# Two attention heads tile by tile in turn, their products with V in the two column halves of TensorE

### What does this kernel compute?

```python
# q, k, v: (4, 8, 576, 64)
scores = scale * np.matmul(q, k.transpose(0, 1, 3, 2))
thresh = np.max(scores, axis=-1, keepdims=True) - tau
scores = np.where(scores >= thresh, scores, -1000000000.0)
scores = scores - np.max(scores, axis=-1, keepdims=True)
attn = np.exp(scores)
attn = attn / (np.sum(attn, axis=-1, keepdims=True) + 1e-09)
attn_out = np.matmul(attn, v)
x = np.ascontiguousarray(attn_out.transpose(0, 2, 1, 3)).reshape(B * S, H * D)   # 2304 x 512
# experts: w1 (8, 512, 1024), w2 (8, 1024, 512)
noisy_logits = x @ w_gate + np.log1p(np.exp(x @ w_noise)) * noise
top2 = np.argpartition(-noisy_logits, 2, axis=1)[:, :2]      # weights top2_w by softmax
out[mask] += top2_w[mask, k, None] * (np.maximum(x[mask] @ w1[e], 0.0) @ w2[e])
# dense: w_in (512, 2048), w_out (2048, 512)
h = out @ w_in
result = np.where(h > 0.0, h, np.exp(np.minimum(h, 0.0)) - 1.0) @ w_out
```

### Which lines change?

The tiles of two heads alternate: turn at takes head 2 * pair + at % 2. Every second turn PE does the product with V for a pair of tiles, head a in column half a, so the halves hold finished sums of two heads. A pair is turned back with two transposes of 64 rows each in place of the matmuls with `fold`, and one DVE instruction writes both heads' results. Four heads of q, k and v are held. The loops of SP and POOL over heads are unrolled, and the router's steps stand at other turns. At the end of attention each row tile is turned back and followed up by itself; the last two scatters of the last batch are one; the rows of padding are written from two queues. For the first and the last block of the experts the hidden activations go through a ReLU on ACT and transposes on PE instead of transposes on DVE. Matmuls whose results nobody reads are put ahead of the first block, ahead of the last product, and between the experts and the dense pair.

```diff
-    HEADS_IN = 3
+    HEADS_IN = 4
+    PT = 2 * NT
+    PAIRS = NHEAD // 2
...
-        v_sb = sb("v_sb", [P, 2, KB + 1, DH], F32, a)
-        pt = sb("pt", [P, 2, KB, P], F32, a)
-        ot = sb("ot", [P, NT + 2, P], F32, a)
-        fold = sb("fold", [P, DH], F32, a)
+        v_sb = sb("v_sb", [P, HEADS_IN, KB + 1, DH], F32, a)
+        pt = sb("pt", [P, 3, KB, P], F32, a)
+        ot = sb("ot", [P, NT + 3, P], F32, a)
...
+        def head_of(at):
+            pair, i = divmod(at, PT)
+            return 2 * pair + i % 2
+
+        def rows_at(at):
+            return at % PT // 2
+
+        def tail_of(at):
+            return NT + at % 3
+
+        def sums_of(u):
+            return u % NT
+
+        def back_at(at):
+            pair, i = divmod(at - PT - 2, PT)
+            if pair < 0:
+                return None
+            if pair % (H // 2) >= H // 4:
+                return pair * NT + i if i < NT else None
+            return pair * NT + i // 2 if i % 2 == 0 else None
...
+            for n in range(NHEAD):
+
+                sp.wait_ge(sm["split_done"], CREDIT + 2 * n)
+                sp.dma_start(q_raw[:, :], q2[n:n + 1, 0:DH, :]).then_inc(sm["raw_loaded"], 16)
+                sp.dma_start(k_raw[:, :], k2[n:n + 1, :, :]).then_inc(sm["raw_loaded"], 16)
+                if n % 4 == 0:
+                    c = n // 4
+                    if c > 1:
+                        sp.wait_ge(sm["chunk_lo"], CREDIT + c - 1)
+                    sp.dma_start(w_raw[:, c % 2, :], chunks[c:c + 1, :, :]).then_inc(w_raw_ld[c % 2], 16)
+                if n >= HEADS_IN:
+
+                    sp.wait_ge(sm["pv_done"], CREDIT + NT * (n // 2 - 1))
+                sp.dma_start(v_sb[:, n % HEADS_IN, :, :], v2[n:n + 1, :, :]).then_inc(v_loaded[n % HEADS_IN], 16)
+            sp.wait_ge(sm["pad_ready"], CREDIT + 2)
+            for e in range(1, NE, 2):
+                row = sp.value_load(pad_i[0:1, e:e + 1], min_val=0, max_val=NE * ROWS - P)
+                sp.dma_start(x_routed[bass.ds(row, P), :], e_sb[:, 0, 0:D]).then_inc(sm["padded"], 16)
...
-                    pool.wait_ge(sm["qk_done"], CREDIT + NT * (n - HEADS_IN + 1))
-                pool.dma_start(q_pair[:, s, 0:S], q2[bass.ds(n, 1), :, :]).then_inc(hi_loaded[s], 16)
-                pool.dma_start(k_hi[:, s, :], k2[bass.ds(n, 1), :, :]).then_inc(hi_loaded[s], 16)
-                if h % 2 == 0:
-                    c = b * 4 + h // 2
-                    col = bass.ds(c * CH, CH)
-                    pool.dma_start(w_hi[:, col], chunks[bass.ds(c, 1), :, :]).then_inc(w_hi_ld[0], 16)
-                if b > 1 and h == 1:
-                    scatter(x_rows[b % 2], 3, 5)
+                    pool.wait_ge(sm["qk_done"], CREDIT + PT * (n // 2 - 1))
...
+            scatter(x_rows[(NB - 1) % 2], 0, 2 * KB, idx_last)
+            pool.wait_ge(sm["idx_merged"], CREDIT + 2)
+            pool.indirect_dma_start(
+                out=x_routed, out_offset=bass.IndirectOffsetOnAxis(ap=idx_last[:, KB:KB + 1], axis=0),
+                in_=x_rows[(NB - 1) % 2][:, KB, :], in_offset=None).then_inc(sm["scattered"], 16)
...
+                    if at > 2 and at % 2 == 1:
+                        u = (at - 3) // 2
+                        both = slice(sums_of(u), tail_of(at) + 1, tail_of(at) - sums_of(u))
                         copy(ot[:, both, :], ps[:, O_BANK, 0:2 * P].rearrange("p (a r) -> p a r", a=2), "ev_done")
                     else:
-                        copy(ot[:, tail_of(t), :], ps[:, O_BANK, P:2 * P], "ev_done")
-                    copy(pt[:, t % 2, :, 0:r], ps[:, T_BANK, :].rearrange("p (k r) -> p k r", k=KB)[:, :, 0:r], "ev_done")
+                        copy(ot[:, tail_of(at), :], ps[:, O_BANK, P:2 * P], "ev_done")
+                    copy(pt[:, at % 3, :, 0:r], ps[:, T_BANK, :].rearrange("p (k r) -> p k r", k=KB)[:, :, 0:r], "ev_done")
...
+            def relu(b):
+
+                for n in range(FH):
+                    act.wait_ge(sm["s1_done"], CREDIT + b * FH + n + 1)
+                    act.wait_ge(sm["ht_done"], CREDIT + b)
+                    nc.scalar.activation(h_sb[:, n * 512:(n + 1) * 512], h_banks(b % 2)[:, n, :], ACT.Relu)\
+                      .then_inc(sm["relu_done"], 1)
...
+                def normalize(u, sums):
+                    pair, j = divmod(u, NT)
+                    of, g = divmod(pair, H // 2)
+                    r, n = rows_of(j), 2 * pair % HEADS_IN
+                    dve.wait_ge(sm["inverted"], CREDIT + pair + 1)
+                    if g == 0 and of > 1:
+
+                        dve.wait_ge(sm["scattered"], 16 * 2 * NT * (of - 1))
+                    quarters = x_rows[of % 2][0:r, j, :].rearrange("p (a c k i) -> p a c k i", a=2, c=DH // Q, k=KC)
                     nc.vector.tensor_tensor(
-                        quarters[:, :, c:c + DH // Q, (h % H) * DH // P, :],
-                        sums[0:r, 0:hi - lo, :].rearrange("p j (c i) -> p j c i", i=Q),
-                        row_rcp[0:r, h % 2, lo:hi].unsqueeze(2).unsqueeze(3).to_broadcast([r, hi - lo, DH // Q, Q]),
+                        quarters[:, :, :, g, :], sums[0:r, :, :].rearrange("p a (c i) -> p a c i", i=Q),
+                        row_rcp[0:r, n:n + 2, j:j + 1].unsqueeze(3).to_broadcast([r, 2, DH // Q, Q]),
...
-            hidden(0, 0)
-            with dve.Fori(0, BLOCKS // 2) as b2:
+            x_low(1)
+            h_low(0)
+            dve.wait_ge(sm["xlo_done"], CREDIT + 2)
+            x_turn(2)
+            with dve.Fori(0, BLOCKS // 2 - 1) as b2:
                 hidden(b2 * 2 + 1, 1)
                 hidden(b2 * 2 + 2, 0)
+            hidden(BLOCKS - 2, 1)
...
-                def back(place, h, j):
-                    r = rows_of(j)
-                    return pe.matmul(place[0:r, :], ot[:, j, 0:r], fold[:, :], start=True, stop=True)
+                def back(places, u):
+                    r = rows_of(u % NT)
+                    for a in range(2):
+                        part = slice(a * DH, (a + 1) * DH)
+                        tr = pe.transpose(places[a][0:r, :], ot[part, sums_of(u), 0:r], ident[part, part])
+                    return tr
...
-                    halves = [ps[DH * a:DH * (a + 1), bank, 0:r] for a in range(2)]
-                    for k, a in ((0, 0), (2, 1), (1, 0), (3, 1)):
-                        pe.matmul(halves[a], v_sb[:, h % 2, k, :], pt[:, t % 2, k, 0:r], start=(k % 2 == 0), stop=(k == 3))
-                    pe.matmul(halves[0], v_sb[:, h % 2, KB, :], ot[:, tail_of(t), 0:r], start=False,
-                              stop=True).then_inc(sm["pv_done"], 1)
+                        for a in range(2):
+                            pe.wait_ge(v_loaded[heads[a]], CREDIT + 16 * (2 * pair // HEADS_IN + 1))
+
+                    pe.wait_ge(sm["ev_done"], CREDIT + (2 * (2 * u + 2) + 1 if 2 * u + 2 < NB * TILES else 2 * NB * TILES))
+                    halves = [ps[DH * a:DH * (a + 1), O_BANK, 0:r] for a in range(2)]
+                    for k in range(KB):
+                        for a in range(2):
+                            pe.matmul(halves[a], v_sb[:, heads[a], k, :], pt[:, (2 * u + a) % 3, k, 0:r], start=(k == 0), stop=False)
+                    for a in range(2):
+                        mm = pe.matmul(halves[a], v_sb[:, heads[a], KB, :], ot[:, tail_of(2 * u + a), 0:r], start=False, stop=True)
+                    mm.then_inc(sm["pv_done"], 1)
...
+                    if t % 2 == 1 and (t > 1 or route):
+                        times_v((b * TILES + t - 3) // 2)
...
-                    times_v(TILES - 2)
                     pe.wait_ge(sm["mask_done"], CREDIT + NB * TILES)
-                    back(ps[:, 3, 0:DH], H - 2, NT - 1)
-                    times_v(TILES - 1)
-                    pe.wait_ge(sm["ot_last"], CREDIT + 2)
-                    pe.wait_ge(sm["ot_last"], CREDIT + 2)
                     for j in range(NT):
-                        mm = back(ps[:, j // 2, (j % 2) * DH:(j % 2 + 1) * DH], H - 1, j)
-                    mm.then_inc(sm["qk_done"], 1)
+                        u = NT * (PAIRS - 1) + j
+                        if j == NT - 1:
+                            times_v(u)
+                            pe.wait_ge(sm["ot_last"], CREDIT + 1)
+                        else:
+                            pe.wait_ge(sm["ev_done"], CREDIT + 2 * (2 * u + 3) + 1)
+                        r = rows_of(j)
+                        pe.transpose(ps[0:r, LAST_BANK[j], 0:P], ot[:, sums_of(u), 0:r], ident[:, :]).then_inc(sm["qk_done"], 1)
...
+            def h_transpose(b, n):
+                pe.wait_ge(sm["relu_done"], CREDIT + FH * n)
+                for f in range(FC):
+                    tr = pe.transpose(ht[:, f, :], h_sb[:, f * P:(f + 1) * P], ident[:, :])
+                tr.then_inc(sm["ht_done"], 1)
+
+            def idle_matmuls(n, bank):
+                for _ in range(n):
```

(121 more changed lines are left out.)

121 lines of the change are left out of this document (41 added, 80 removed).

### Where does the old version spend its time?

How to read it: one execution, slowest core, us unless ns; L and a number is a source line. 1 busy time by engine, 2 the same in 40 slices (tenths; PEclk the granted TensorE clock), 3 DMA queues, 4 the chain that set the end, 5 groups by cost and what they waited for, 6 DMA issues and landing times.

```text
span 1379.3 us, 25374 instructions
## 1 busy us (share of the span) xinstructions
PE 1290.0 (94%) x7816; PEld 1084.7 (79%) x7817; DVE 961.5 (70%) x2244; ACT 484.1 (35%) x948; POOL 417.6 (30%) x368
## 2 busy tenths in 40 slices
PE   6999999999962999999999999985899999999999
PEld 5788888888852787877878778864789898989897
DVE  6887897987954998898988988892744444434332
ACT  4677667667640122111111112211122222222222
POOL 5443454464322505144152441502701010000000
PEclk9999999999985999999999999996999999999999
DMA  6544456465325546547666476515401010101000
GB/s 184 146 133 135 130 161 178 122 202 154 91 70 170 174 130 205 184 151 244 196 190 185 150 243 203 177 46 176 137 4 65 7 61 9 59 11 58 15 9 23
DMA packets 86974, 171.95 MB, mean 125 GB/s; under 512 B 11264, under 2 KB 38656, under 8 KB 86912
## 3 DMA queue, kind: packets, MB, share of 16 engines
q0 software_dynamic: 25792, 79.70, 18.6%
q1 hardware_dynamic: 27856, 66.26, 15.5%
q10 hardware_dynamic: 33264, 25.18, 6.3%
HBM read 143.54 MB, written 27.53 MB: 124 GB/s over the span
## 4 chain that ended last, share of the span: by engine, by line
PE 74%; DVE 10%; DMA 7%; issue 4%; POOL 2%; ACT 1%; ACTq 1%; PEldq 0%; DVEq 0%; POOLq 0%; SPq 0%
PE ps L1090 6%; PE ps L1105 5%; DVE ps L922 5%; PE ps L1231 5%; PE ps L1229 5%; PE ps L1213 5%; PE ps L1230 5%; PE ps L1214 4%; PE ps L1215 4%; DMA xb<-x_routed 4%; PE ps L1176 4%; PE ps L1165 4%; PE ps L1167 4%; PE ps L1178 4%; PE ps L1166 4%; PE ps L1177 4%
## 5 line engine op out<-in xcount | busy, mean ns | idle before, releaser
L922 DVE STREAM_TRANSPOSE ps<-ps 32x256 f32<-32x256 f32 x688 | 319.8, 465 | 18.1 <-PE ps L1167 7.6
L376 POOL TENSOR_TENSOR w_lo<-w_raw,w_hi 128x1024 fp32r<-128x1024 f32 x80 | 191.8, 2405 | 191.2 <-DMA w_hi<-chunks 121.9
L1165 PE MATMUL ps<-w_hi,xb_hi 128*128 x344 | 138.2, 402 | 27.2 <-DVE xb_lo L915 27.2
L774 DVE TENSOR_REDUCE row_max<-ps 128x1 f32<-128x576 f32 x160 | 120.8, 755 | 54.0 <-PE ps L1082 52.1
L984 DVE TENSOR_SCALAR g_raw<-ex 128x384 f32<-128x384 f32 x96 | 43.2, 450 | 150.1 <-ACT ex L630 150.1
L1176 PE MATMUL ps<-w_hi,ht_hi 128*128 x344 | 137.6, 400 | 10.1 <-DVE ht_lo L931 10.1
L516 ACT ACTIVATE e_sb<-ps,stat,exp_scale 128x576 f32<-128x576 f32 x160 | 134.1, 838 | 15.3 <-DVE stat L785 15.2
L1167 PE MATMUL ps<-w_hi,xb_lo 128*128 x344 | 137.8, 401 | 0.0
L1178 PE MATMUL ps<-w_hi,ht_lo 128*128 x344 | 136.8, 398 | 0.0
L1166 PE MATMUL ps<-w_lo,xb_hi 128*128 x344 | 136.7, 397 | 0.0
L1213 PE MATMUL ps<-xt_hi,w_hi 128*128 (+1 forms) x384 | 132.7, 346 | 3.5 <-DVE g_raw L987 1.9
(11 more groups left out here) (183 smaller groups left out, 2460.1 us busy)
## 6 DMA issues: line engine op xcount, KB each, us to landing
w_raw<-chunks SPq DMA_DIRECT2D x80, 512.0 KB, 3.6
w_hi<-chunks POOLq DMA_DIRECT2D x16, 2048.0 KB, 12.3
xb<-x_routed ACTq DMA_DIRECT2D x180, 64.0 KB, 2.6
y_routed<-y_sb ACTq DMA_DIRECT2D x43, 256.0 KB, 2.4
k_raw<-k SPq DMA_DIRECT2D x32, 288.0 KB, 3.7
q_pair<-q POOLq DMA_DIRECT2D x32, 288.0 KB, 3.2
k_hi<-k POOLq DMA_DIRECT2D x32, 288.0 KB, 3.4
w_hi<-chunks POOLq DMA_DIRECT2D x16, 512.0 KB, 5.5
```

The costliest lines, as they stand in the source:

```text
L376: nc.gpsimd.tensor_tensor(w_lo[:, col], w_raw[:, s, :], w_hi[:, col].bitcast(F32), ALU.subtract).then_inc(sm["chunk_lo"], 1)
L922: tr = nc.vector.transpose(ht[32 * c:32 * c + 32, :, rows], h_banks(par)[rows].rearrange("p n (k c i) -> p (n k) c i", c=4, i=32)[:, :, c, :])
L1165: pe.matmul(h_banks(par)[:, n, :], xb_hi[:, k, :], w_hi[:, at], start=(k == 0), stop=False)
```

### How long did it take before?

| What | Value |
|---|---|
| time, median of 3 runs | 1380.66 us (1379.09 to 1382.12) |
| the profiled execution: its own time | 1380.86 us |
| its span in the profile | 1379.3 us |
| busy over the span | PE 94%, DVE 70%, ACT 35%, POOL 30% |
| 0 to 40 us (start) | PE 26.24 us busy |
| 250 to 400 us (attention) | PE 145.31, DVE 123.44, ACT 101.14, POOL 68.49 us busy |
| 400 to 440 us (attention to experts) | PE 8.56 us busy, granted clock 0.62, then 0.50 |
| 540 to 600 us (experts) | PE 59.01, DVE 52.26 us busy, granted clock 1.00 |
| 940 to 1000 us (experts to dense) | PE 41.11 us busy, granted clock 0.83 |

### Did it help?

About level: a run takes 0.36% more time than it did.

The changed kernel takes 1386.99 us (median of 20 runs, 1382.43 to 1394.77) where the kernel before takes 1383.45 us in runs beside it (20 runs, 1378.81 to 1385.58): a ratio of 1.0036, 95% interval 1.0022 to 1.0051. The profiled execution took 1385.59 us, with a span of 1384.0 us against 1379.3. Of the 20 runs the five with the lowest granted clock (0.975) took 1389.38 to 1394.77 us, and the five with the highest (0.983 and 0.984), the profiled execution among them, took 1382.43 to 1385.59.

What follows compares the result with a forecast made beforehand. PE was taken to set attention's pace until DVE is full. Gains of 32 us in the tiles and 13 at the seams, less 5 at the start, made 40 us, so 1341 us, range 1326 to 1362.

Steps and rivals of the forecast that it cites:

- The saving of PE: In attention on PE: 0.18 us a tile from alternating four passes between halves, about 0.1 from two small transposes replacing the fold.
- the pace of 2.16 us taken for all 160 tiles: In attention: PE about 2.08 us, DVE nearly the same, imperfect meshing; 2.16 us a tile, 0.20 less, 32 us over 160.
- DVE's idle time averaged over 130 us: In attention, ahead of DVE's row maximum: 12.2 us idle over 55 tiles, 0.22 a tile, limiting what PE's saving counts.
- the second head being needed in the second turn: At the start of attention: the second head is needed already in the second turn, estimated to cost 5 us more.
- The seams: First block's rows about 3 us, first and last block's transposes 4 each, clock some 4: 15 us, counted as 13.
- the wait for the first block's rows: Ahead of the experts' first block: PE waits up to 27.2 us; one scatter less and two-queue padding save about 3.
- The rival named in the forecast: At 15 changes of pair: loading and splitting two heads stalls PE 4 us each, 60 us, about 1400 us; slower: chance 0.04.

### Why was the prediction wrong?

The forecast was 1341 us, 40 us faster. The kernel became 0.36% slower, and its profiled span 4.7 us longer.

**The main cause of the lost time is that DVE is held up by POOL, which the forecast had no term for.** POOL subtracts the high parts of q and k for the next heads, in instructions of 1.4 us, and often those of the experts' weights right behind them, in one of 2.4 us. In the changed kernel the end of a pair of heads releases the loads for this work (POOL issues one at 83.0 us) and, some 6 us later, DVE's addition of 1e-9 to the row sums, so that the two meet. The addition then takes up to 3.58 us in place of 0.17, and two instructions of the router in one turn took 1.44 and 3.63 us. With POOL's subtractions for q and k made over 64 of 576 columns, the low parts of the others being left out, the changed kernel took 1368.7 us, 17.6 us less by the ratios to the kernel before (0.9909 against 1.0036), some 4 of them at the start; the same edit took 0.13% (to 1381.7 us) from the kernel before, within its uncertainty. Counted in the traces up to the last tile, as what small DVE instructions took beyond 0.2 us under POOL's subtractions, the held time is 28.4 us in the changed kernel, 8.0 in the kernel before and 2.8 in the changed kernel with short subtractions. With the addition alone left out, the changed kernel took 1378.28 us, ratio 0.9971 to the kernel before: that one instruction of 10 elements a partition, run 16 times, decided the sign. The cost reaches the end because PE, relieved, now waits for DVE. PE's waits from 45 to 390 us (total, times, longest), in the kernel before, the changed kernel, and the changed kernel without the addition:

```profile
PE ps L1090 <- DVE p_sb L793: 2.9, 5, 1.6
```

```profile
PE ps L1115 <- DVE p_sb L811: 28.6, 23, 5.0
```

```profile
PE ps L1114 <- DVE p_sb L811: 19.6, 14, 5.0
```

The Trainium skill, page "SBUF — State Buffer", section "Who interferes with whom", says that VectorE and GpSimd share a pair of SBUF ports as an exclusive lock, and that VectorE needs it for a `tensor_scalar` in a two-port mode and for two inputs in SBUF (the latter against GpSimd's reads). By that rule the addition and the router's instructions block and a reduction from PSUM does not, and the trace agrees: the addition took 3.40 us in place of 0.17, while a row maximum that overlapped the same chain of subtractions took its usual 0.74 us.

**Behind some of the held instructions TensorE's clock falls as well, and this too the forecast lacked.** In the kernel before PE is busy for 351 of the 355 us from tile 10 to the last, and the granted clock is 0.50 (1.2 GHz in place of 2.4) once, for 3.4 us from 56.7 us, a mean of 1.00; the mean is 1.00 also with short subtractions and with more work in the router. In the changed kernel PE is busy for 319 of 358 us, and the clock is 0.50 three times, for 3.4 us each from 94.8, 186.9 and 289.3 us, a mean of 0.99. Each time PE has just waited for DVE behind a held instruction (2.2 us until 94.3, 5.0 until 187.1 and 2.4 until 289.0); behind others it stayed at full speed. With the addition left out the mean is 0.97 and with the router's steps in their former turns 0.96. What this costs by itself was not isolated.

**The saving of PE was right.** The forecast put 0.18 us a tile on alternating the last four passes between the halves and 0.1 us on the way back. By the distances between starts a pair's product takes 1.24 us in place of 1.60, 0.18 us a tile; the two transposes take 0.20 us in place of 0.37, 0.09 a tile. PE is busy 32 us less from tile 10 to the last.

**The step that failed first is the pace of 2.16 us taken for all 160 tiles.** It used DVE's idle time averaged over 130 us, 0.22 us a tile. That idle time is not spread evenly. In the third batch of heads of the kernel before, DVE idles 11.1 us in the first 20 tiles (busy 38.3 of 49.4 us) and 3.4 us in the last 20 (43.2 of 46.6), where the router runs. There DVE had next to no slack already, and PE's saving is worth nothing. That this is so in both kernels is shown by adding 30 small DVE instructions to each round of the router, on top of the short subtractions: 19.4 us more within the tiles of the changed kernel, 18.3 in those of the kernel before, where three rounds at 0.23 us each make 20.7.

Where the router does not run and nothing is held up, the forecast pace was even beaten: with the short subtractions, or with the addition left out, the 30 tiles from tile 10 take 62.6 us, 2.09 each. When both kernels have the short subtractions, the 90 tiles without router take 17.8 us less in the changed one, 0.20 us each as forecast, and the 59 tiles with router take 4.1 us more, where the forecast had 12 less. So of the 30 us expected from tile 10 on, 14 are there once most of POOL's holding is gone (341.1 against 355.1 us), 16 are not, and the holding takes 16.8 us (357.9 against 341.1), which turns the 14 into a loss of 2.8.

The loss in the router's tiles is explained in part. With the short subtractions the last 20 tiles of the third batch take 48.3 us against 46.7 before; there one instruction of the router was still held by POOL's subtraction for the experts' weights, 1.77 us in place of 0.20, and the granted clock was 0.50 for 3.4 us behind it. In the fourth batch, with nothing held, the last 19 tiles take 44.4 us against 43.6 in the kernel before. Why they take more at all stays open. Putting the router's steps back into their former turns did not help, it cost 0.7%.

**The start was mis-sized.** The forecast had 5 us for the second head being needed in the second turn. Tile 10 comes 10.5 us later, although the first ten tiles themselves were to save 2. PE waits 22.5 us for POOL in place of 12.4. With the second head loaded from the very start and POOL's first subtraction for the experts' weights put behind it, tile 10 comes 4.4 us earlier; with POOL's subtractions for q and k shortened, 4.1 us.

**The seams came out below the forecast of 13 us.** From the last tile to the experts 4.0 us are gained, and over the experts, with their first and last block transposed on PE and ReLU on ACT, 7.4 us, near the forecast. This 7.4 is the best case: in the profiled executions of the five other kernels with the same experts this stretch took 514.9 to 520.4 us, where it took 513.8 here and 521.2 in the kernel before, so that 1 to 6 us is what they gained. Of the 27.2 us that the forecast named as the wait for the first block's rows, 24.4 are that wait. And 2.8 us are given back in the dense pair. POOL makes the low parts of the dense weights ahead of its second gather; this chain begins at 968.1 us in place of 964.7, since the loads that it needs are issued behind POOL's first gathers, which wait for the stored rows of the experts (944.2 us in place of 940.8), and PE waits 6.54 us for the gathered rows in place of 1.65. The granted clock from 940 to 1000 us is 0.97 in place of 0.83, with the matmuls that nobody reads ahead of it, but a clock does not shorten such a chain. What each of the seams' changes is worth alone was not tried.

**The rival named in the forecast had the right side and the wrong mechanism.** It had PE stall at each change of pair because the next heads come late, for 1400 us. After the first 40 us PE waits for a head nowhere in the trace. The stall at the changes of pair is DVE's, on POOL, and together with the router's held instructions it costs 16.8 us, not 60.

The distance to the forecast adds up, in the spans: 4.7 + 40 = 44.7 us are 32.8 from tile 10 to 159 (forecast -30, measured +2.8; 16.8 of them are the holding by POOL, 16 the pace that the router's tiles did not allow), 7.5 at the start (forecast +5 less 2, measured +10.5) and 4.4 in the seams and behind them (forecast -13, measured -8.6).

### What carries over to other kernels?

Before a gain on the busiest engine is multiplied by the number of tiles, read the next engine's idle time by stretches: turns in which it has none give nothing back. When an order of work is changed, look for which small DVE instructions with operands in SBUF now fall on POOL's long ones, since it is the meeting, not the size, that costs: 10 elements a partition took 3.6 us. Leaving such an instruction out was worth 9 us here. Moving it away from the event that also releases POOL should do the same, but was not tried.

### What did the runs show of the hardware?

- DVE's `tensor_scalar` from SBUF to SBUF on 128x10 float32 takes 167 ns alone and up to 3.58 us while POOL runs `tensor_tensor` in SBUF. DVE's reciprocal with the same operands takes 208 to 216 ns in all 16 places, under POOL's subtractions too.
- What held and what did not, among DVE instructions begun under POOL's subtractions up to the last tile: the addition took 0.51 to 3.58 us (10 of 10), the router's instructions with two inputs in SBUF 1.08 to 3.63 us, a cast of 128x10 in SBUF 1.20 us. The row maximum from PSUM took 741 to 758 ns (28 of 28) and the mask, with one input in PSUM, 797 to 818 ns (29 of 29), as elsewhere.
- A held DVE instruction ends within 0.1 us of the end of a subtraction on POOL, but not always of the one that it began under. The addition of 88.97 us began under a subtraction that ended at 90.01 and ended at 92.37, after the next one of 2.36 us, which followed without a gap. An instruction of the router that began at 179.64 us got in at the first end: it ended at 181.08, under a subtraction that ended at 181.02, though POOL's next had begun at 180.99.
- The same holding is there in the dense pair of both kernels: in the kernel before a subtraction of 128x384 on DVE took 2.41 us at 977.2 us and 0.56 us at 989.3, and in the changed one a subtraction of 128x384 on DVE took 2.22 us at 980.5 us, under POOL's work on the weights, and 0.56 us at 999.1 us, after it.
